# The first head's decay row: spread over the partitions by a matrix product instead of through DRAM, and its keys doubled before its mask

### What does this kernel compute?

```python
def _attn_ref(q, k, v, f):                 # q, k, v: (4, 8, 576, 64), f: (4, 8, 576)
    scores = scale * np.matmul(q, k.transpose(0, 1, 3, 2))
    log_f = np.log(np.clip(f, 0.0001, 1.0))
    cum = np.cumsum(log_f, axis=-1)
    decay = cum[:, :, :, None] - cum[:, :, None, :]
    scores = np.where(causal, -1000000000.0, scores + decay)
    ...                                    # softmax over the keys
    return np.matmul(attn, v)

x = attn_out as (2304, 512)
x = (sigmoid(x @ w_gate) * (x @ w_val)) @ w_out        # width 1536
out = elu(x @ w2_in) @ w2_out                          # width 2048
```

### What does the change do?

The first head's row is no longer read back from DRAM. TensorE multiplies a row of 128 ones with row 0 of `cs`, in float32, into PSUM (banks 0 and 1), and ScalarE copies the result twice to SBUF. GpSimd's mask of head 0 waits for those copies; in step 0 it doubles the keys first and adds the mask of tile 4 after. The other 31 heads' rows go through DRAM as before, and the write of `cs` to DRAM stays.

```diff
+        row0 = flat[:, 2 * 512 - S:2 * 512]
...
             sp.wait_ge(s_cum, 16)
-            load_decay(0)
             load_decay(1)
...
-                if t >= QT - 2:
-                    pool.wait_ge(s_decay[h % 2], 32 * (h // 2) + 32)
+                if h == 0 and t >= QT - 2:
+                    pool.wait_ge(s_first, QT - t)
+                elif t >= QT - 2:
+                    pool.wait_ge(s_decay[h % 2], 32 * ((h + 1) // 2))
...
-                pool.wait_ge(s_mask, QT * h + 1)
+                need(pool, s_mask, QT * h + 1 if h > 0 else 0)
...
-                hide(s, 4)
-                double_k(s)
+                if s == 0:
+                    double_k(s)
+                    hide(s, 4)
+                else:
+                    hide(s, 4)
+                    double_k(s)
...
+            def first_decay():
+
+                act.wait_ge(s_row0, 1)
+                for a in range(2):
+                    nc.scalar.copy(decay[:, 0, a, :], row0).then_inc(s_first, 1)
+
             for s in STEPS:
+                if s == 0:
+                    first_decay()
                 exps(s, 4)
...
                     if 0 <= s < VAL_STEP:
+                        pe.wait_ge(s_first, 2)
                         spare_products(2)
...
+            def spread_row():
+
+                pe.wait_ge(s_dec, 4)
+                pe.wait_ge(s_ones, 1)
+                for lo, hi in ((0, S - 512), (S - 512, S)):
+                    last = nc.tensor.matmul(row0[:, lo:hi], ones[0:1, 0:P], cs[0:1, lo:hi], start=True, stop=True)
+                last.then_inc(s_row0, 1)
+
             spare_products(5)
             for s in STEPS:
+                if s == 0:
+                    spread_row()
                 scores(s, 4)
```

More of the change, by code:

```diff
@@ L162, in fused_kernel @@
         s_decay = [sem(f"s_decay{i}") for i in range(2)]
+        s_row0 = sem("s_row0")
+        s_first = sem("s_first")
         s_mask = sem("s_mask")
```

### Where does the old version spend its time?

How to read it: one execution, slowest core, us unless ns; L and a number is a source line. 1 busy time by engine, 2 the same in 40 slices (tenths; PEclk the granted TensorE clock), 3 DMA queues, 4 the chain that set the end, 5 groups by cost and what they waited for, 6 DMA issues and landing times.

```text
span 1090.7 us, 15390 instructions
## 1 busy us (share of the span) xinstructions
PE 1069.0 (98%) x5666; PEld 916.5 (84%) x5666; DVE 520.6 (48%) x1080; ACT 436.0 (40%) x934; POOL 302.2 (28%) x521
## 2 busy tenths in 40 slices
PE   4999999999999999999999999999999999999998
PEld 4998888888888888888899888888888888888897
DVE  4688777777662553433231344443343333343343
ACT  3777777777773222222221121222222222222232
POOL 2789887877762421000010122100000000000000
PEclk8999999999999999999999999999999999999999
DMA  5677788888753734222130343310100020010010
GB/s 121 163 197 205 189 219 213 210 209 207 208 146 99 232 88 143 70 97 77 49 107 2 96 136 87 97 30 0 50 29 0 1 73 1 1 54 1 1 39 20
DMA packets 124378, 108.11 MB, mean 99 GB/s; under 512 B 64080, under 2 KB 86608, under 8 KB 124304
## 3 DMA queue, kind: packets, MB, share of 16 engines
q1 hardware_dynamic: 123248, 106.88, 35.7%
q10 hardware_dynamic: 1056, 0.26, 0.1%
HBM read 78.72 MB, written 28.39 MB: 98 GB/s over the span
## 4 chain that ended last, share of the span: by engine, by line
PE 92%; DVE 3%; DMA 2%; ACT 1%; issue 1%; POOL 1%; SPq 0%; DVEq 0%; POOLq 0%
PE ps L992 19%; PE ps L994 19%; PE ps L993 18%; PE ps L1111 18%; PE ps L987 5%; PE ps L968 5%; PE ps L952 2%; PE ps L953 2%; PE ps L1005 2%; PE ps L930 2%; DVE pt L756 1%; DMA stage<-in_moe_w_gate_dram 1%; ACT pt L649 1%; DVE wgo L756 1%; PE ps L982 0%
## 5 line engine op out<-in xcount | busy, mean ns | idle before, releaser
L993 PE MATMUL ps<-acts,wgo 128*128 128x512 f32 (+1 forms) x460 | 169.2, 368 | 0.0
L994 PE MATMUL ps<-acts,wgo 128*128 128x512 f32 (+1 forms) x460 | 169.2, 368 | 0.0
L992 PE MATMUL ps<-acts,wgo 128*128 128x512 f32 (+1 forms) x460 | 169.1, 368 | 0.0
L756 DVE TENSOR_TENSOR hid<-gval,hid 128x512 fp32r<-128x512 f32 (+1 forms) x140 | 92.1, 658 | 90.1 <-ACT hid L743 51.5
L992 PE MATMUL ps<-acts,wv 128*128 128x512 f32 (+1 forms) x340 | 131.7, 387 | 0.0
L1111 PE MATMUL ps<-wgo,hid 128*128 128x512 f32 x540 | 130.8, 389 | 0.0
L994 PE MATMUL ps<-acts,wv 128*128 128x512 f32 (+1 forms) x340 | 125.7, 370 | 0.0
L993 PE MATMUL ps<-acts,wv 128*128 128x512 f32 (+1 forms) x340 | 125.4, 369 | 0.0
L741 ACT ACTIVATE sig<-ps 128x512 f32<-128x512 f32 (+1 forms) x80 | 44.4, 555 | 198.6 <-PE ps L994 198.6
L898 DVE TENSOR_SCALAR sig<-sig 128x512 f32<-128x512 f32 (+1 forms) x80 | 32.1, 401 | 186.3 <-ACT sig L741 186.3
L1111 PEld LDWEIGHTS ps<-wgo,hid 128*128 128x128 f32 x540 | 100.7, 188 | 20.5
(11 more groups left out here) (80 smaller groups left out, 1844.9 us busy)
## 6 DMA issues: line engine op xcount, KB each, us to landing
decay<-cum_scratch SPq DMA_DIRECT2D x64, 288.0 KB, 4.7
xp<-x_scratch SPq DMA_DIRECT2D x48, 256.0 KB, 4.1
x_scratch<-xo SPq DMA_DIRECT2D x64, 144.0 KB, 2.9
val_scratch<-gval SPq DMA_DIRECT2D x36, 256.0 KB, 2.7
vbuf<-val_scratch SPq DMA_DIRECT2D x36, 256.0 KB, 2.7
stage<-in_moe_w_out_dram SPq DMA_DIRECT2D x28, 256.0 KB, 4.1
rawv<-in_v_dram SPq DMA_DIRECT2D x32, 128.0 KB, 2.5
y_scratch<-yev SPq DMA_DIRECT2D x4, 1024.0 KB, 5.2
```

Of the source, the lines that this page charges most:

```text
L756: return nc.vector.tensor_tensor(dst, src, hi_part.bitcast(F32), ALU.subtract)
L992: nc.tensor.matmul(o, w(0), x(0), start=start, stop=False)
L993: nc.tensor.matmul(o, w(0), x(1), start=False, stop=False)
L994: return nc.tensor.matmul(o, w(1), x(0), start=False, stop=stop)
```

### How fast was the old version?

| what | value |
|---|---|
| median of the timed runs | 1091.74 us |
| the profiled execution, its own time | 1092.45 us |
| its span in the profile | 1090.7 us |
| granted TensorE clock, mean | 0.995 |
| PE busy | 1069.0 us, 98% of the span |
| DVE, ACT, POOL busy | 520.6, 436.0, 302.2 us (48%, 40%, 28%) |
| PE busy in the first of 40 slices (27.3 us each), in tenths | 4 |
| PE busy in each of the next 38 slices, in tenths | 9 |
| share of PE in the chain that ended last | 92% |

### Faster or slower?

The kernel needs nearly the same time, 0.46% less.

The changed kernel takes 1086.96 us, the median of 6 runs (1086.12 to 1088.19), against 1091.8 us before (6 runs). The ratio is 0.9954, with a 95% interval from 0.9945 to 0.9964: 0.46% faster, or 4.8 us by the medians. The profiled execution took 1086.84 us, with a span of 1085.1 us.

What follows compares the result with a forecast made beforehand. The prediction took TensorE (98% busy) to bound the kernel, except in its first 27 us. An earlier start, 5.4 us, and a sooner full clock, 1.4 us, sum to 6.8 us: 1084.9 us, range 1082.9 to 1087.7.

Steps and rivals of the forecast that it cites:

- The first term: Head 0's start: the first maxima begin near 11.3 us instead of 16.73, a gain of 5.4 us.
- The second term: Head 0's step: without the long idle stretch TensorE is back at 2.4 GHz sooner, counted as 1.4 us.
- the gain passes to the end: Behind the start, TensorE is 98% busy with no transfer wait seen up to 400 us, so all 6.8 us should last.
- The way to a slower kernel: Later, one more full step at lowered clock takes 9 us more, giving 1095.3 us; slower by over 0.2%: chance 0.02.

### Why was the prediction right in its direction and 2 us too low?

The forecast was 1084.9 us (1082.9 to 1087.7), and the kernel took 1086.96 (1091.8 before).

**The main cause.** The gain comes from head 0's start. The first scores waited for GpSimd, which waited until 13.7 us for the decay row from DRAM and only then doubled the keys; now the row comes from a matrix product and two copies, and the keys are doubled without waiting for it. The first row maxima (tile 4 of head 0) begin at 10.76 us in one trace of the changed kernel and at 11.41 in another, where they began at 16.73. With the order on GpSimd changed alone they began at 14.09 us, and the kernel took 1089.65 us; with the row product alone they began at 12.60, and it took 1088.91. Both parts are needed for the whole gain.

**The first term, 5.4 us from the earlier start, held.** The forecast put the first maxima at 11.3 us, from a row product of 2.2 us and scores at half pace. The product took 1.34 us in one execution and 2.50 us in another of the same program, and the start came 5.97 and 5.32 us earlier. In the first case the row was no longer the last to arrive: the low part of the queries, ready at 9.8 us, was. The scores then ran at full pace and took 0.5 us less than in the kernel before, which is nearly all of what 5.97 has over 5.4.

**The second term, 1.4 us from a clock that is back sooner, is the step that failed.** The forecast said that without the long idle stretch TensorE should be back at 2.4 GHz sooner. It was sooner by the clock on the wall, but the work had moved forward just as far. In the first traced execution the granted clock fell to half at about 10.7 us and rose again at about 17.6 us, so head 0's step ran mostly at half clock as before; in a second one products came to full pace only near 16.0 us.

Nor was the long idle stretch all that kept the clock low: in every trace, that of the kernel before too, the five transposes at 6.3 us, which lie ahead of that stretch, ran at half pace (1.21 to 1.27 us, against 0.71 later).

The distance from head 0's first maxima to head 1's was 8.26 us before, and 8.97 and 7.97 us after, so behind head 0's start the term was worth -0.7 and +0.3 us instead of +1.4. Head 1's maxima began 5.26 and 5.61 us earlier than before. Set against the 5.4 of the first term, the clock gave about -0.1 and +0.2 us in all. The end came 4.8 us earlier by the medians; the 0.5 us between that and the 5.26 lie within the scatter of single executions (the traced one of the kernel before took 1092.45 us, 0.65 above its median). The result still lies inside the stated range only because the range was wide enough for a clock term of nothing.

**What the term would have been.** The mechanism itself is real, and larger than forecast: with the idle stretch of the old kernel filled with products of the identity, and nothing else changed, the distance was 6.23 us and the kernel took 1088.8 us against 1091.92. What failed is the belief that the changed kernel would get it by itself.

With TensorE put to work from 2 us on and its two short gaps filled, the granted clock did not fall, and the distance in the changed kernel was 7.40 us. What was left was another wait: GpSimd takes v of head 0 ahead of the keys of head 1, and that transfer landed at 15.3 us. The medians, 1085.72 us against 1087.12 for the changed kernel beside it, point the same way, but their intervals overlap. With the two gaps filled and no earlier work, the traced execution ran at half pace until 15.2 us although TensorE was never idle from 4 us on, its first maxima came at 13.12 us, and the median was 1088.26 us. What decides when the clock first rises stays open.

**That the gain passes to the end held.** Head 1's maxima were 5.26 us earlier in the trace, those of the last head 5.3 us (312.2 against 317.5), the end of the span 5.6 us.

**The way to a slower kernel, one more full step of TensorE work at half clock, did not come.** The fall itself came, at once and not later, and lasted 6.8 us in the first trace, in place of one from 11.7 to 22.0 us before. Behind 18 us neither trace of the changed kernel shows a half clock.

The Trainium skill, "TensorE: Matmul & The Clock Gate", section "What's actually happening", says that the clock is set by an activity window that runs freely and does not start anew with the kernel, so that the moment of the rise varies from run to run. The row product at 1.34 and 2.50 us in two executions of one program agrees that it varies. The page gives the scatter as about half a microsecond; here the rise came ahead of 7.5 us in one execution and near 16.0 us in the other, and the measurement decides. Why the scatter is so much larger here, no run shows.

### What carries over to other kernels?

When a first transfer is taken off the path, read what arrives last behind it: here three things (the mask, the doubled keys, the queries' low part) came within some two microseconds of each other, and each part of the change alone gave only some of the gain. Work moved forward into a kernel's first microseconds can move into the time when TensorE's clock is still half; here that time ended anywhere between 7.5 and 16 us. Count such work at half pace, and book a clock gain only when a trace shows it: here not even 10 us of work without a gap secured it. Filling products can cost as much as they give when they run at half pace themselves: with the two gaps filled alone, the same kernel took between 1084.6 and 1091.2 us.

### What did the runs show of the hardware that was not expected?

- The pace at the start is not fixed. One program ran the same row product in 1.34 us and in 2.50 us; products at half clock have little over half the pace of the later ones (five transposes in 1.27 us against 0.71).
- The granted clock in the records does not show the half clock at the start. In the repeat of the changed kernel (us; busy time of PE, PEld, DVE, ACT, POOL; granted clock; DMA share; GB/s):

```profile
4.00:6.30 2.30, 2.26 (x10) 2.29 (x11) 1.55 (x2) 2.00 (x3) 0.00 (x0) 1.00 0.54 121
6.30:8.80 2.50, 2.50 (x9) 1.80 (x9) 1.00 (x3) 1.33 (x3) 0.35 (x1) 1.00 0.12 30
8.80:10.70 1.90, 1.90 (x5) 0.77 (x4) 0.99 (x2) 0.76 (x3) 0.32 (x1) 1.00 0.37 118
```

  The column says 1.00 for the stretch in which the row product took 2.50 us. In this trace the stored record of the clock has its first entry at 16.0 us, the rise to full, and the column prints 1.00 ahead of it. Up to there the durations of like instructions tell the pace, and the column does not. The Trainium skill, "TensorE: Matmul & The Clock Gate", section "Seeing it yourself", warns that such records of the clock have been seen to be unreliable. This trace shows no wrong entry, only none ahead of the first rise.
- The clock fell behind a short gap too: in the first trace of the changed kernel TensorE had idled for 1.03 us, from 8.8 to 9.8 us, and the granted clock went to half at about 10.7 us, just as a second gap of 0.97 us began. With both gaps filled and the same row product, it did not fall.
- Work without a gap did not bring a quick rise: in one trace TensorE was busy for all of the 10.26 us from 4.04 to 14.30 us, and full pace came near 15.2 us. In another, the kernel before with its idle stretch filled, TensorE was at work from 4.04 us on as well, and full pace came near 9.9 us.
